# The low halves of the weights of three MLP blocks: subtracted by VectorE, two units ahead, where GpSimd did it

## The edit

VectorE gets a function that subtracts the low half of a unit, and calls it at the end of each unit's work for the unit two further on. GpSimd keeps the subtractions of units 0 and 1, which fall into the attention. The waits of the subtraction on `w_hi` and on `unit` are those of before.

```diff
         def pool_weights(po, u):
             po.wait_ge(w_hi, u + 1)
-            if u >= 2:
-                po.wait_ge(unit, u - 1)
             po.tensor_tensor(wlo[u % 2][:, :], raw[u % NW][:, :], whi[u % NW].bitcast(F32), ALU.subtract).then_inc(w_lo, 1)
...
             branch(po, load_flag(po), general_pool)
-            for u in range(2, NU):
-                pool_weights(po, u)
...
+        def dve_weights(ve, u):
+            ve.wait_ge(w_hi, u + 1)
+            ve.wait_ge(unit, u - 1)
+            ve.tensor_tensor(wlo[u % 2][:, :], raw[u % NW][:, :], whi[u % NW].bitcast(F32), ALU.subtract).then_inc(w_lo, 1)
...
                 if kind == "y" and i == YU - 1:
                     dve_out(ve, blk)
+                if u + 2 < NU:
+                    dve_weights(ve, u + 2)
```

## What the kernel has to compute

```python
x = attention(q, k, v)                       # (2, 768, 512)
x_prev = shift_by_one_token(x)
xk, xr = mu_k*x + (1-mu_k)*x_prev, mu_r*x + (1-mu_r)*x_prev
k = np.maximum(xk @ w_k, 0.0)                # 512 -> 1024
v = k * k @ w_v                              # 1024 -> 512
r = 1.0 / (1.0 + np.exp(-(xr @ w_r)))        # 512 -> 512
x = r * v
xn = (x - mean(x)) / np.sqrt(var(x) + 1e-06) * g_ln
out = x + np.maximum(xn @ w_ch1, 0.0) @ w_ch2    # 512 -> 2048 -> 512
```

## Baseline

| | before |
|---|---|
| time, median of 3 runs | 536.3 us (536.11 to 536.8) |
| the profiled execution: time, span | 536.06 us, 534.0 us |
| granted TensorE clock | 1.0 |
| busy: TensorE matmul | 523.6 us (98%) |
| busy: ScalarE | 248.9 us (47%) |
| busy: GpSimd, of it the low halves (78 subtractions, 2425 ns each) | 235.2 us (44%), 189.1 us |
| busy: VectorE | 208.8 us (39%) |
| chain that ended last | PE 86%, DVE 8%, ACT 3% |

### Profiler output for the unedited kernel

The page is one execution under the profiler, slowest core; times in us unless marked ns, Lnnn a source line. Parts: engine busy times, 40 slices in busy tenths (PEclk is TensorE's granted clock), DMA queues, the critical chain, the costliest instruction groups (busy, mean ns, idle before and its releaser), DMA issues.

```text
span 534.0 us, 7636 instructions
## 1 busy us (share of the span) xinstructions
PE 523.6 (98%) x2752; PEld 422.8 (79%) x2752; DVE 208.8 (39%) x516; ACT 248.9 (47%) x497; POOL 235.2 (44%) x169
## 2 busy tenths in 40 slices
PE   7999999999999999999999999999999999999997
PEld 5878887888778888888887788888888888888885
DVE  6898874526974022200179750222052012221002
ACT  6889884657565434412155654443233213333110
POOL 2467665434433443534435243444433534435341
PEclk9999999999999999999999999999999999999999
DMA  5656651233223323223253223233232235232302
GB/s 177 196 156 193 196 167 48 80 101 97 82 77 96 103 80 118 80 87 110 80 182 94 79 80 113 85 83 115 79 108 87 82 94 183 79 118 80 87 32 79
DMA packets 40983, 56.85 MB, mean 106 GB/s; under 512 B 4080, under 2 KB 25584, under 8 KB 40944
## 3 DMA queue, kind: packets, MB, share of 16 engines
q1 hardware_dynamic: 39072, 53.20, 32.5%
q10 hardware_dynamic: 1872, 3.15, 1.7%
HBM read 53.19 MB, written 3.15 MB: 105 GB/s over the span
## 4 chain that ended last, share of the span: by engine, by line
PE 86%; DVE 8%; ACT 3%; issue 2%; DMA 1%; ACTq 0%; DVEq 0%
PE bank L633 12%; PE bank L636 12%; PE bank L632 12%; PE bank L592 12%; PE bank L579 8%; PE bank L581 8%; PE bank L550 5%; PE bank L530 4%; PE bank L515 4%; PE bank L586 3%; PE bank L584 3%; DVE x_f L882 3%; ACT x_f L721 1%; PE bank L648 1%; DVE stats L919 1%
## 5 line engine op out<-in xcount | busy, mean ns | idle before, releaser
L469 POOL TENSOR_TENSOR wlo<-raw,whi 128x1024 fp32r<-128x1024 f32 x78 | 189.1, 2425 | 249.9 <-PE bank L636 126.7
L712 ACT ACTIVATE whi<-raw 128x1024 fp32r<-128x1024 f32 x75 | 79.4, 1058 | 118.3 <-PE bank L636 118.3
L633 PE MATMUL bank<-whi,up_lo 128*128 128x512 f32 x240 | 94.5, 394 | 0.0
L904 DVE SCALAR_TENSOR_TENSOR up_lo<-bank,up_hi 128x512 fp32r<-128x512 f32 x48 | 33.2, 692 | 114.6 <-ACT up_hi L754 114.6
L632 PE MATMUL bank<-whi,up_hi 128*128 128x512 f32 x192 | 75.8, 395 | 0.0
L636 PE MATMUL bank<-wlo,up_hi 128*128 128x512 f32 x192 | 75.7, 394 | 0.0
L579 PE MATMUL bank<-z_hi,whi 128*128 128x512 f32 x192 | 75.6, 394 | 0.0
L581 PE MATMUL bank<-z_lo,whi 128*128 128x512 f32 x192 | 75.5, 393 | 0.0
L754 ACT ACTIVATE up_hi<-bank 128x512 fp32r<-128x512 f32 x48 | 28.7, 597 | 79.3 <-PE bank L592 79.3
L939 DVE SCALAR_TENSOR_TENSOR x_tok<-bank,rstd,x_tok 128x512 f32<-128x512 f32 x12 | 9.0, 751 | 116.0 <-PE bank L636 116.0
L633 PEld LDWEIGHTS bank<-whi,up_lo 128*128 128x128 f32 x240 | 45.1, 188 | 10.5
(11 more groups left out here) (100 smaller groups left out, 757.2 us busy)
## 6 DMA issues: line engine op xcount, KB each, us to landing
raw<-in_moe_w_ch SPq DMA_DIRECT2D x48, 512.0 KB, 3.6
qk_cell<-in_qk_cells SPq DMA_DIRECT2D x24, 308.0 KB, 3.8
raw<-in_moe_w_k SPq DMA_DIRECT2D x12, 512.0 KB, 3.5
raw<-in_moe_w_v SPq DMA_DIRECT2D x12, 512.0 KB, 3.5
v_cell<-in_v_cells SPq DMA_DIRECT2D x24, 192.0 KB, 2.4
raw<-in_moe_w_r SPq DMA_DIRECT2D x6, 512.0 KB, 3.5
out<-x_tok ACTq DMA_DIRECT2D x12, 256.0 KB, 2.2
counts_i<-in_n_local ACTq DMA_DIRECT2D x1, 1.0 KB, 2.3
```

The lines of the kernel that those rows point to most:

```text
L469: po.tensor_tensor(wlo[u % 2][:, :], raw[u % NW][:, :], whi[u % NW].bitcast(F32), ALU.subtract).then_inc(w_lo, 1)
L633: pe.matmul(o, x_lo_[:, f, ts], hi[:, w], start=False, stop=False, skip_group_check=True)
L712: ac.activation(whi[u % NW], raw[u % NW][:, :], ACT.Copy).then_inc(w_hi, 1)
L904: ve.scalar_tensor_tensor(up_lo[:, tile, :], g_bank(use), 0.0, up_hi[:, tile, :].bitcast(F32), ALU.max, ALU.subtract).then_inc(up_lo_done, 1)
```

## Expected

The prediction took TensorE to bound the kernel, with only two 1.3 us waits removable: 536.3 - 2.6 = 533.7 us. It forecast 533.8 us, 532.8 to 536.0 in 8 of 10 cases.

## Measured

The kernel now needs 0.78% less time.

| | before | after |
|---|---|---|
| time, median | 536.2 us (4 runs, 536.06 to 536.8) | 532.27 us (4 runs, 532.11 to 532.81) |
| the profiled execution: time, span | 536.06 us, 534.0 us | 532.17 us, 530.4 us |
| busy: VectorE / GpSimd | 208.8 / 235.2 us | 285.0 / 51.1 us |
| one low half, 128x1024 | 2425 ns on GpSimd | 1220 ns on VectorE |
| first `x_tok` of v0 / v1 starts at | 142.38 / 290.81 us | 139.19 / 285.75 us |

The changed kernel takes 0.9922 of the time of before (95% interval 0.9904 to 0.9939): 3.9 us less. The median of before now counts the profiled execution too, so it differs by 0.1 us from the one at the top. Executions differ a little in the granted clock as well: of 19 runs of the kernel before, those at 1.000 took 536.14 us in the median, those at 0.994 to 0.996 took 536.73.

What follows compares the result with a forecast made beforehand.

Steps and rivals of the forecast that it cites:

- two pairs of mixes: In v0 and v1: each pair takes 3.56 us, held by GpSimd; 1.5 us without it, giving back about 4 us.
- Three subtractions by VectorE before `x_tok`: Before the gating in v0 and v1: about 1.4 us each, partly filling waits for ScalarE; start about 140.1 instead of 142.38.
- the two waits for the turn: In blocks 0 and 1, TensorE waits 1.3 us each for the last centred tokens; both vanish, 2.6 us saved.
- The strongest way to a slower end: Mixes slow from another cause, `x_tok` 4.2 us later in both blocks: 544.7 us; any slower result had chance 0.07.
- TensorE's own pace: All time outside the two waits in blocks 0 and 1: set by TensorE itself and taken as unchanged.

## Review

### Why the prediction was right in its way and short in its size

The main cause of the outcome: while TensorE runs the second layer of blocks 0 and 1 (v0, v1), GpSimd's subtractions held VectorE's mixes of the next block, so that VectorE came late to `x_tok`, the gating that starts the layer norm, and TensorE waited for it, 1.74 us in block 0 and 1.77 in block 1. With only the six subtractions that overlap these mixes moved to VectorE the kernel took 532.32 us, as with all 76 moved (532.27, before 536.2); with only these six left on GpSimd it took 535.41, and with six further subtractions by GpSimd at those times, whose results nobody needs, the changed kernel took 541.06.

- Which way, and by what: right. The prediction read two pairs of mixes at 3.56 us as held by GpSimd and expected 1.5 without it; they took 1.62 and 1.41. In the trace before, the low half of a mix that started at 127.58 us, inside a GpSimd subtraction from 126.54 to 129.15, took 2.13 us where it takes 0.69 alone, and ended 0.56 us after GpSimd. The Trainium skill has the rule, on its page SBUF — State Buffer, section Who interferes with whom: a VectorE instruction with two SBUF inputs contends with a GpSimd instruction that reads SBUF, and "Issue order, not op shape, decides who blocks." The trace agrees.
- Three subtractions by VectorE before `x_tok`: the prediction charged 1.4 us each from a pair of half-size operations; they took 1.22. The Trainium skill has a formula for an fp32 `tensor_tensor` addition, on its page VectorE: DVE Perf Modes, section The TRN2 errata; for 1024 elements the estimate by it is 1224 ns. The trace shows 1220 for this subtraction. `x_tok` was forecast at 140.1 us and started at 139.19, and the last centred token was ready at 147.02 (its centring by ScalarE started at 146.30 and took 0.72), forecast near 147.9. TensorE came to the turn at 148.52, so 1.5 us of slack are left.
- What the delay was worth: this is the step that failed. The prediction said that TensorE's "only idle time on another engine's work that counts is 2.6 us", the two waits for the turn, and took just these off: 536.3 - 2.6 = 533.7 us. In the records TensorE stopped for longer, 3.5 us in all. First, the idle time in the row of a wait begins at the modelled end of the last matmul, and matmuls overlap (they start 0.23 us apart and last 0.39 in the records); start to start, the turn came 1.46 and 1.42 us later than it could have, not 1.3. Second, the next block's first matmul waited too, 0.23 and 0.29 us, a term that the prediction put at nothing. This matmul needs the PSUM bank that `x_tok` empties. The waits of the weight loads in the kernel before had that gap, `PEld bank L584 <- ACT whi L712: 1.0, 2, 0.5` (total, times, longest), but under the name of an engine whose work for this unit had ended at 136.87 us, 6 us before. By the code and the times it is `x_tok`: in the kernel before, its first ended at 143.06 and TensorE's next matmul started at 143.17; with the six subtractions made twice by VectorE 143.23 and 143.33; with GpSimd's six unneeded subtractions, in block 1, 298.15 and 298.25. Third, 0.2 to 0.3 us of the gain lie outside the span, which the prediction took as unchanged; every kernel with any of these subtractions on VectorE shows them (time less span 1.74 to 1.85 us, before 1.98 to 2.08), and their cause stays open.
- So the time came to 532.27 us, below the range that began at 532.8: a range whose low end allows for a gain of 3.5 us is too narrow when the gain is two full stalls whose size had been read from one row.
- The strongest way to a slower end, `x_tok` delayed by VectorE's own subtractions with the mixes still slow, did not come, since the mixes were freed. That such a delay costs time is shown: with the six subtractions made twice, which put `x_tok` at 142.55 us without any hold, the kernel took 536.34 us; at a granted clock of 1.000 it took 535.70, so that 3.5 of the 3.9 us were gone.
- That a low half lands sooner, at 1.2 us instead of 2.4, is worth nothing that shows: with 70 of the 76 back on GpSimd the time was 532.32 us. TensorE's own pace stayed the same, 0.23 us from matmul to matmul before and after.

### What to carry to other kernels

Before moving work from GpSimd to VectorE, look for VectorE operations whose durations differ for the same shape; where the long ones lie under a GpSimd instruction, the move gives back the hold, and only those few instructions need moving that overlap a stretch in which VectorE is behind. Price a stall of TensorE by the distance of matmul starts, before and after, and look at the first matmul after a stage as well as at the row that carries the wait: one late producer can be waited for twice, once for a bank and once for its data. Then check how much slack is left: here 1.5 us, and a VectorE that comes later by more than that makes TensorE wait for the turn again.

### What the runs showed of the hardware

The hold is selective. These are groups of VectorE's instructions by shape in the kernel before, from 92 us on (busy us, mean ns, then idle time before):

```profile
L904 DVE SCALAR_TENSOR_TENSOR up_lo<-bank,up_hi 128x512 fp32r<-128x512 f32 x48 | 33.2, 692 | 114.6 <-ACT up_hi L754 114.6
...
L882 DVE SCALAR_TENSOR_TENSOR x_f<-xT,mur,x_f 128x512 f32<-128x512 f32 x8 | 14.0, 1772 | 2.0 <-ACT x_f L721 1.7
...
L917 DVE TENSOR_TENSOR x_tok<-bank,gate 128x512 f32<-128x512 f32 x12 | 8.3, 691 | 17.0 <-PE bank L636 17.0
```

and in the kernel after:

```profile
L900 DVE SCALAR_TENSOR_TENSOR up_lo<-bank,up_hi 128x512 fp32r<-128x512 f32 x48 | 33.2, 692 | 71.6 <-ACT up_hi L750 71.6
...
L913 DVE TENSOR_TENSOR x_tok<-bank,gate 128x512 f32<-128x512 f32 x12 | 8.3, 690 | 0.2 <-PE bank L632 0.2
...
L878 DVE SCALAR_TENSOR_TENSOR x_f<-xT,mur,x_f 128x512 f32<-128x512 f32 x8 | 5.8, 750 | 0.2
```

The mix with both tensors in SBUF took 1772 ns on average beside GpSimd, where one of each two was held, and 750 without it; the operations that read one of their two inputs from PSUM (`bank`) took 692 and 691 ns before, 692 and 690 after, and the `x_tok` that started at 144.12 us, inside a GpSimd subtraction from 143.25 to 145.67, took its 0.69. The hold works both ways: the GpSimd subtraction that started at 137.68 us, 0.17 us after a mix, took 2.85 us where the one at 143.25, with no such neighbour at its start, took 2.42. Of GpSimd's 76 subtractions from 92 us on, exactly the six that start during a mix took 2.57 to 2.89 us; the other 70 took 2.36 to 2.43.

TensorE's clock can add to the price of a long stop. When GpSimd's six unneeded subtractions were added to the changed kernel, TensorE, until then busy at a granted clock of 1.00, stood for 3.29 us before the matmul at 141.46 us; the windows view of that run, in steps of 1 us (window, length, busy us and count, granted clock, DMA share, GB/s):

```profile
140.00:141.00 1.00, 0.00 (x0) 0.78 0.00 0
141.00:142.00 1.00, 0.54 (x1) 0.50 0.00 0
...
147.00:148.00 1.00, 1.00 (x5) 0.80 1.04 368
148.00:149.00 1.00, 1.00 (x6) 1.00 0.13 44
```

The granted clock fell during the stop to 0.50, the level of 1.2 GHz, and stayed there until some time after 147 us; until then matmuls came 0.43 us apart instead of 0.23. This execution took 542.54 us. Of the other three of the same kernel, two had a mean granted clock of 1.000 and took 540.65 and 540.84 us, so executions of one and the same program differ in this; no trace of those two was kept, and what decides it stays open. In the kernel before, the waits of 1.3 us for the turn left the clock at 1.00.
